# Attention scores in four 64x64 tiles over pairs of PSUM banks, with one bank for value products, ahead of two gated layers

## The diff under test

Each group's scores now fill two PSUM banks instead of one. Bank `a` takes the products of partitions 64a to 64a+63 (every other head). Within a bank the 128 output partitions are two sets of 64 queries (`c`) and the columns hold two heads (`j`), so the eight score matmuls go to four different 64x64 quarters of the array, two times each. The mask matmul becomes two of half the width. The score ring holds two groups rather than three (banks 0 to 3), value products have bank 6 alone, and the transposed probabilities are read in the new order. Value sums are copied from PSUM once per batch (four copies on VectorE); GpSimd copies them from there to the other two slots. All value tiles of the first batch are summed before the loop. The first query tile is loaded in the split form that later ones have, so ScalarE alone copies it; nine idle matmuls, not two, follow its transposes. Loads of gate and value weights stand behind later value windows, and the coefficients are loaded and used later.

```diff
-        def score_bank(g):
-            return psum[:, (0, 1, 3)[g % 3], :].rearrange("p (h c) -> p h c", h=HP)
+        def score_banks(g):
+            at = 2 * (g % 2)
+            return psum[:, at:at + 2, 0:HP // 2 * P].rearrange("p a (j c) -> p a j c", j=HP // 2)
         def o_bank(g):
-            return psum[:, (2, 6)[g % 2], 0:HP * TQ].rearrange("p (h c) -> p h c", h=HP)
+            return psum[:, 6, 0:HP * TQ].rearrange("p (h c) -> p h c", h=HP)
         def bank_number(n):
-            return (4, 5, 2, 6)[n % 4] if n < 2 * len(FIRST_TURNS) else 4 + n % 2
+            return (4, 5, 6, 3)[n % 4] if n < 2 * len(FIRST_TURNS) else 4 + n % 2
-        WEIGHTS_BEHIND = [8, 11, 13, 16, 19]
+        WEIGHTS_BEHIND = [13, 15, 18, 20]
-        START = FIRST_TURNS + [("v", n) for n in range(NTILE - 1)]
+        START = FIRST_TURNS + [("v", n) for n in range(NTILE)]
         def by_parity(kind, b, t):
-            return kind != "v" and (kind, NTILE * b + t) not in FIRST_TURNS
+            return kind == "q" or (kind == "k" and b > 0)
...
+            def spread_value_sums(g):            # GpSimd, for 0 < g % NG < VS
+                pool.wait_ge(vsum_copied, HP * (g // NG + 1))
+                if g >= VS:
+                    pool.wait_ge(o_ready, g - VS + 1)
+                pool.wait_ge(win_ready, g + KS + 1)
+                pool.wait_ge(probs_ready, g + 1)
+                nc.gpsimd.tensor_copy(v_win[TK:KEYS, g % VS, :], v_win[TK:KEYS, (g // NG * NG) % VS, :]
+                                      ).then_inc(vsum_spread, 1)
...
         # VectorE, ahead of the loop
-            take_queries(-1)
             max_and_bias(0)
             max_and_bias(1)
             invert_total(0)
-            for i in range(VS):
-                copy_value_sums(i)
-            take_queries(0)
+            copy_value_sums(0)
...
                 copy_pT(g)
-                if g >= NG and g % NG < VS - 1:
-                    copy_value_sums(g + 1)
...
             def scores(g):
-                if g >= 3:
-                    pe.wait_ge(exp_ready, HP * (g - 2))
+                if g >= 2:
+                    pe.wait_ge(exp_ready, HP * (g - 1))
-                mm(bank[:, :, 0:KEYS], pick[:], masks[:, kind, :].unsqueeze(1).to_broadcast([P, HP, KEYS]),
-                   start=True, stop=False)
-                for h in range(HP):
-                    for a in range(2):
+                for a in range(2):
+                    mm(banks[:, a, :, 0:KEYS], pick[:],
+                       masks[:, kind, :].unsqueeze(1).to_broadcast([P, HP // 2, KEYS]), start=True, stop=False)
+                for j in range(HP // 2):
+                    for a, c in ((0, 0), (1, 1), (0, 1), (1, 0)):
                         side = slice(a * D, (a + 1) * D)
-                        last = mm(bank[side, h, 0:KEYS], q_T[side, g // GT % 2, h, at], k_win[side, g % KS, h, :],
-                                  start=False, stop=(h == HP - 1))
+                        h = c * (HP // 2) + j
+                        last = mm(banks[c * TQ:(c + 1) * TQ, a, j, 0:KEYS], q_T[side, g // GT % 2, h, at],
+                                  k_win[side, g % KS, h, :], start=False, stop=(j == HP // 2 - 1))
...
             def weigh_values(g):
-                if g >= 2:
-                    pe.wait_ge(xl_ready, g - 1)
+                if g >= 1:
+                    pe.wait_ge(xl_ready, g)
...
-                        keep_going(2)
+                        keep_going(9 if half[0] == "q" else 2)
```

More of the change, by code:

```diff
@@ L186, in attention_and_two_layers @@
         k_summed = sem("k_summed")
-        q_copied = [sem(f"q_copied{i}") for i in range(2)]
+        q_copied = sem("q_copied")
         v_summed = sem("v_summed")
         vsum_copied = sem("vsum_copied")
+        vsum_spread = sem("vsum_spread")
         scores_ready = sem("scores_ready")
@@ L262, in halves_at @@
             if g == 0:
-                found += halves("v", NTILE - 1) + halves("q", 1)
+                found += halves("q", 1)
             n, r = divmod(g + 2 * GT - 1, GT)
@@ L301, in keys_copied @@
             return [(k_copied, 3 * t + 2 + r)] + ([(k_odd_copied, t + 1)] if r else [])
-        def queries(n, i, a):
-            return q_T[a * D:(a + 1) * D, n % 2, :, i:TILE:2]
         bank_before = {n: max((i for i in range(n) if bank_number(i) == bank_number(n)), default=None)
@@ L351, in load_weights @@
             def load_weights(n):
[L353 to L357, removed]
+                if n % 2 == 0:
+                    load_gate(n // 2)
                 else:
-                    load_val(n // 3)
+                    load_val(n // 2)
             loads = [(-2 if m < NAT else last_use[tiles[m - NAT]], "tile", m) for m in range(len(tiles))]
@@ L376, in _ @@
                 load_val(i)
+            sp.dma_start(coef[:, 0:4], coef_a.partition_broadcast(P)).then_inc(coef_in, 16)
+            sp.dma_start(coef[:, 4:6], coef_b.partition_broadcast(P)).then_inc(coef_in, 16)
             w2o_rows = w2_out.rearrange("(m p) n -> p m n", p=P)
@@ L465, in cut_low1 @@
                         gv_raw[:, :, ds(j * (2 * P) + u * P, P)], b * FT1 + j * 2 + u, w_in_hi, w_in_lo)
+            def spread_value_sums(g):
[6 more added lines that the diff above has]
+                                      ).then_inc(vsum_spread, 1)
+                pool.wait_ge(vsum_spread, (VS - 1) * (g // NG) + g % NG)
             for g in range(KS):
@@ L479, in _ @@
                     gather_keys(g + KS)
+                if 0 < g % NG < VS:
+                    spread_value_sums(g)
                 if N_G - 3 <= g < N_G - 1:
@@ L540, in take_halves @@
                             act.wait_ge(scores_ready, GT * (n - 1))
-                        nc.scalar.mul(q_T[:, n % 2, :, r:TILE:2], bank, SCALE).then_inc(q_copied[0], 1)
-                    elif kind == "k":
+                        nc.scalar.mul(q_T[:, n % 2, :, r:TILE:2], bank, SCALE).then_inc(q_copied, 1)
+                    else:
                         for i in range(2 if r == 0 else 1):
@@ L545, in take_halves @@
                                            bank[i * D:(i + 1) * D]).then_inc(k_copied, 1)
-                    else:
-                        nc.scalar.mul(queries(t, 0, r), bank[0:D], SCALE).then_inc(q_copied[0], 1)
             def high_x(g):
@@ L563, in exponentials @@
                 for h in range(HP):
-                    nc.scalar.activation(probs[:, g % 3, h, :], score_bank(g)[:, h, 0:KEYS], ACT.Exp,
+                    nc.scalar.activation(probs[:, g % 3, h, :], score_banks(g)[:, h // 2, h % 2, 0:KEYS], ACT.Exp,
                                          bias=bias[:, g % 3, h:h + 1],
@@ L590, in _ @@
             high_x(N_G - 1)
-            act.wait_ge(coef_in, 32)
-            nc.scalar.activation(coef[:, 6:8], coef[:, 4:6], ACT.Abs).then_inc(coef_ready, 1)
             def cut_high1_out(b, j, u):
@@ L698, in _ @@
             act.wait_ge(w2_in_s, 16)
+            act.wait_ge(coef_in, 32)
+            nc.scalar.activation(coef[:, 6:8], coef[:, 4:6], ACT.Abs).then_inc(coef_ready, 1)
             act.wait_ge(coef_ready, 1)
@@ L736, in _ @@
             nc.vector.memset(pT[:], 0.0).then_inc(idle_ready, 1)
[L738 to L745, removed]
             def take_keys(g):
@@ L765, in max_and_bias @@
                     dve.wait_ge(exp_ready, HP * (g - 2))
-                nc.vector.reduce_max(bias[:, g % 3, :], score_bank(g)[:, :, 0:KEYS], AX_X, negate=True
-                                     ).then_inc(bias_ready, 1)
+                nc.vector.reduce_max(bias[:, g % 3, :].rearrange("p (a j) -> p a j", a=2),
+                                     score_banks(g)[:, :, :, 0:KEYS], AX_X, negate=True).then_inc(bias_ready, 1)
             def invert_total(g):
@@ L827, in _ @@
                     low_x(g - 1)
-                    take_queries(g)
                 if g > 0 and g % NG == 0:
@@ L916, in bank_copied @@
                 if kind == "v":
-                    return [(vsum_copied, HP * VS * (b + 1))]
+                    return [(vsum_copied, HP * (b + 1))]
                 if kind == "k":
                     return keys_copied(b, t, r)
-                own = q_copied[0:1] if by_parity(kind, b, t) else q_copied
-                return [(copied, NK * b + 2 * t + r + 1) for copied in own]
+                return [(q_copied, NK * b + 2 * t + r + 1)]
             def use_half(half):
@@ L953, in scores @@
                 i = g % NG
-                pe.wait_ge(q_copied[0], 2 * (g // GT + 1))
-                pe.wait_ge(q_copied[1], 2)
+                pe.wait_ge(q_copied, 2 * (g // GT + 1))
                 pe.wait_ge(win_ready, g + 1)
@@ L958, in scores @@
                     pe.wait_ge(sums_placed, KS * (g // NG) + i + 1)
-                if g >= 3:
-                    pe.wait_ge(exp_ready, HP * (g - 2))
-                bank = score_bank(g)
+                if g >= 2:
+                    pe.wait_ge(exp_ready, HP * (g - 1))
+                banks = score_banks(g)
```

(34 more changed lines are left out.)

## What the kernel has to compute

```python
# q, k, v: (2, 8, 768, 64); block, window = 32, 16
k_sum = k.reshape(B, H, nb, block, D).max(axis=3)
v_sum = v.reshape(B, H, nb, block, D).mean(axis=3)
scores_l = scale * np.matmul(q, k.transpose(0, 1, 3, 2))
mask_l = np.abs(pos[:, None] - pos[None, :]) < window
scores_s = scale * np.einsum('bhsd,bhnd->bhsn', q, k_sum) + np.log(block)
scores_all = np.concatenate([np.where(mask_l, scores_l, -1e9), scores_s], axis=-1)
a = softmax(scores_all)                        # with 1e-9 added to the sum
attn = np.matmul(a, np.concatenate([v, v_sum], axis=2))
x = attn as (1536 tokens, 512)
# layer 1, 512 -> 1536 -> 512
x = (silu(x @ w_gate) * (x @ w_val)) @ w_out
# layer 2, 512 -> 2048 -> 512: a ratio of polynomials as activation
h = x @ w_in
out = (P(h, a) / (Q(abs(h), b) + 1e-6)) @ w_out2
```

## Baseline

| what | before |
|---|---|
| median of three runs | 656.99 us |
| the profiled execution, its own time | 660.16 us |
| the profiled execution, its span | 658.4 us |
| TensorE (PE) busy | 640.1 us, 97% |
| VectorE (DVE) busy | 392.7 us, 60% |
| ScalarE (ACT) busy | 354.5 us, 54% |
| GpSimd (POOL) busy | 357.8 us, 54% |
| granted TensorE clock, 0 to 40 us | 0.91 |
| granted TensorE clock, 60 to 80 us | 0.83 |

### Its profile

How to read it: one execution, slowest core, us unless ns; L and a number is a source line. 1 busy time by engine, 2 the same in 40 slices (tenths; PEclk the granted TensorE clock), 3 DMA queues, 4 the chain that set the end, 5 groups by cost and what they waited for, 6 DMA issues and landing times.

```text
span 658.4 us, 9927 instructions
## 1 busy us (share of the span) xinstructions
PE 640.1 (97%) x3544; PEld 522.2 (79%) x3544; DVE 392.7 (60%) x612; ACT 354.5 (54%) x715; POOL 357.8 (54%) x292
## 2 busy tenths in 40 slices
PE   6798999999999999999999999999999999999997
PEld 3686777888888888888888887888888888888885
DVE  4577664222224222224222239999889888888885
ACT  4486573222223222223222248887788777887774
POOL 3245374444444444444444436777767777677663
PEclk9899799999999999999999999999999999999999
DMA  9889479200000000000000060000010000000001
GB/s 254 167 196 257 127 219 405 108 0 0 0 0 1 0 0 0 0 0 0 0 0 0 0 223 1 2 0 1 0 66 1 0 1 0 31 34 1 1 0 64
DMA packets 55155, 35.59 MB, mean 54 GB/s; under 512 B 36176, under 2 KB 46416, under 8 KB 54608
## 3 DMA queue, kind: packets, MB, share of 16 engines
q1 hardware_dynamic: 55120, 35.13, 18.7%
HBM read 31.98 MB, written 3.15 MB: 53 GB/s over the span
## 4 chain that ended last, share of the span: by engine, by line
PE 91%; DVE 5%; issue 1%; ACT 1%; POOL 1%; DVEq 0%; ACTq 0%; POOLq 0%
PE psum L1029 16%; PE psum L1030 16%; PE psum L1031 16%; PE psum L1105 6%; PE psum L1107 6%; PE psum L1106 6%; PE psum L1003 5%; PE psum L1002 5%; PE psum L1004 5%; PE psum L969 4%; PE psum L991 2%; PE psum L978 2%; PE psum L949 1%; PE psum L963 1%; DVE raw L758 1%
## 5 line engine op out<-in xcount | busy, mean ns | idle before, releaser
L1029 PE MATMUL psum<-xh,w_in 128*128 128x512 f32 (+1 forms) x480 | 187.4, 390 | 1.3 <-POOL w_in L460 1.3
L1030 PE MATMUL psum<-xl,w_in 128*128 128x512 f32 (+1 forms) x480 | 186.8, 389 | 0.0
L1031 PE MATMUL psum<-xh,w_in 128*128 128x512 f32 (+1 forms) x480 | 186.8, 389 | 0.0
L460 POOL TENSOR_TENSOR w_o<-raw,w_o 128x512 fp32r<-128x512 f32 x84 | 108.9, 1297 | 117.3 <-ACT w_o L598 84.7
L805 DVE TENSOR_TENSOR arena<-psum,arena 128x512 f32<-128x512 f32 x36 | 24.9, 691 | 189.8 <-PE psum L1031 189.8
L460 POOL TENSOR_TENSOR w_in<-raw,w_in 128x1024 fp32r<-128x1024 f32 x36 | 86.3, 2396 | 71.9 <-ACT w_in L556 71.9
L1029 PEld LDWEIGHTS psum<-xh,w_in 128*128 128x128 f32 x480 | 90.1, 188 | 20.9 <-POOL w_in L460 1.3
L1031 PEld LDWEIGHTS psum<-xh,w_in 128*128 128x128 f32 x480 | 90.1, 188 | 18.9
L1030 PEld LDWEIGHTS psum<-xl,w_in 128*128 128x128 f32 x480 | 90.1, 188 | 18.4
L598 ACT CAST w_o<-raw 128x512 fp32r (+1 forms) x36 | 22.4, 624 | 125.7 <-PE psum L1004 125.7
L511 POOL TENSOR_TENSOR arena<-arena 128x512 f32<-128x512 f32 x48 | 62.3, 1298 | 44.1 <-ACT arena L671 44.1
(11 more groups left out here) (82 smaller groups left out, 1036.9 us busy)
## 6 DMA issues: line engine op xcount, KB each, us to landing
arena<-in_v SPq DMA_DIRECT2D x24, 192.0 KB, 4.2
arena<-in_moe_w_in SPq DMA_DIRECT2D x1, 4096.0 KB, 15.6
raw<-in_moe_w_gate SPq DMA_DIRECT2D x3, 1024.0 KB, 6.9
raw<-in_moe_w_val SPq DMA_DIRECT2D x3, 1024.0 KB, 8.0
raw<-in_moe_w_out SPq DMA_DIRECT2D x1, 3072.0 KB, 11.1
out<-raw SPq DMA_DIRECT2D x12, 256.0 KB, 2.2
arena<-in_k SPq DMA_DIRECT2D x4, 512.0 KB, 5.5
raw<-in_moe_w_out SPq DMA_DIRECT2D x4, 512.0 KB, 6.1
```

The source lines that it names most:

```text
L460: nc.gpsimd.tensor_tensor(dst[LO], src, dst[HI].bitcast(F32), ALU.subtract).then_inc(lo_done, 1)
L1029: mm(bank, wh, xh[:, m, tok], start=(m == 0), stop=False)
L1030: mm(bank, wh, xl[:, m, tok], start=False, stop=False)
L1031: last = mm(bank, wl, xh[:, m, tok], start=False, stop=(m == KT - 1))
```

## Measured

Change in run time: -0.85%.

The change brought the time to 651.49 us (median of four runs, 650.42 to 651.74) against 657.27 us before (four runs): 5.8 us less. The ratio is 0.9915, 95% interval 0.9901 to 0.9928, so 4.7 to 6.5 us. The range of the prediction, 645 to 654.5 us, holds it; the 8 us of the forecast were more than came.

What follows compares the result with a forecast made beforehand. TensorE was taken to set the end, so what counts is how much sooner the 24 attention groups finish. Savings of 2.4 + 1.5 + 3.5 + 1 - 0.5, about 8 us, gave 649 us, range 645 to 654.5.

Steps and rivals of the forecast that it cites:

- Scores: Score matmuls on all four array quarters: 1.04 to about 0.6 us a group; about 12 TensorE-full groups at 0.3 us give 3.5 us.
- Quiet groups: Groups without turned keys or queries: the 2.37 us loop through ScalarE and VectorE holds no scores, so the gain is nothing.
- The start: Before the first value products: fewer value-sum copies save about 2.4 us; fewer query copies and more idle matmuls about 1.5 us.
- Second batch: At the second batch of value sums: eight copies leave VectorE, saving about 1 us.
- Ring of two, one value bank, GpSimd's copies: Attention loop: the smaller score ring, single value bank and copies on GpSimd add about 0.5 us of waits.
- The way to slower: Quarters do not overlap: scores take about twice 1.04 us, costing 15 us in some 15 full groups; about 667 us; slower 0.06.
- the 2.62 us: A pause in the profile before that no engine explains; it may stay or move, counted as 0.

## Review

### Why the prediction was right, and which step was mis-sized

The main cause of the 5.8 us is the use of four 64x64 quarters by the scores. With the scores put back on two quarters and all else as after the change, the kernel took 655.84 us against 651.49 us, and its ratio to the kernel before was 0.9989, against 0.9915: 4.4 to 4.9 us of the gain belong to the quarters, and everything else in the change together gave about 0.7 us (0.1 to 1.4 us by the interval of that ratio).

**Scores: 1.04 us would become about 0.6 us, with a gain only in groups that also turn tiles, some 12 groups at 0.3 us, 3.5 us.** Right. A group's scores took 0.64 us. From the first value products to those of group 14, a stretch with fourteen groups' scores, that saved 3.4 us, of 0.40 x 14 = 5.6 us by which TensorE's own work shrank. With two quarters and a bank for each side the scores still took 1.04 us, so the second bank alone does not do it; four quarters within one bank were not tried. "TensorEngine Tiling (Array Packing)" of the Trainium skill, section Tiling Modes, says that tiles operate independently. The trace agrees in part: four quarters against two made the sixteen records 1.6 times, not twice, as fast (1.04 / 0.64).

**Quiet groups gain nothing, because the loop of value products, ScalarE's copy, VectorE's subtraction and VectorE's copy of the probabilities holds no scores.** Nearly right: their mean spacing went from 2.38 us with two quarters to 2.33 us with four, and after the change TensorE waits there for VectorE's copy.

**The start: eight fewer copies of value sums save 2.4 us, and fewer query copies with more idle matmuls 1.5 us.** This is the step that failed. The work ahead of the first value products did end much earlier: TensorE had finished the fourth group's scores at 20.5 us. But then it stood for 6.72 us until value window 0 had landed, and the products began at 27.21 us, against 29.25 us before. Behind the pause matmuls ran slower (value products 1.12 us in place of 0.69 us, mean granted clock 0.83 from 20 to 40 us, against 0.91 before), so the second value products came at 31.57 us against 32.06 us: of 3.9 us forecast, 0.5 us was left. Even that came from the faster scores: with nothing but the scores put back on two quarters the second value products came at 32.80 us, so without the quarters the start lost 0.7 us in place of gaining 3.9 us. The prediction read VectorE as the last wait at the start and did not ask when the data of the next step lands. The windows' loads were queued behind key and query tiles whose slots come free with the value sums, and by summing the third value tile early the change itself put a third such tile ahead of them; in the kernel before, the copies and the slower scores ended after that landing and hid it. Loading the first three windows ahead of those tiles gained nothing in the kernel before (657.05 us) and 4.1 us by the ratios, 5.1 us by the medians, in the kernel after (646.41 us), with the pause gone and the clock at 1.00 from 20 to 40 us. So the lost part of the start was DMA order.

**Second batch: eight copies leave VectorE, about 1 us.** Right: with the twelve copies put back, four groups around the second batch took 12.18 us against 10.83 us, 1.35 us more. The whole kernel became only 1.2 us slower, which is not clear of noise; at the start those copies fitted nearly into the wait for the window, and the first value products came 0.5 us later.

**Ring of two, one value bank, GpSimd's copies: 0.5 us of waits.** Not measured by themselves. With ring, bank and copies as after but scores on two quarters the kernel was not slower than before (655.84 us), and from the value products of group 14 to the first gate matmul it took 16.4 us, as in the kernel before with early loads; so any cost of theirs is small.

**The way to slower, quarters that do not overlap,** did not come: it was excluded by the 0.64 us.

The sum was 8 us, with 3.9 us of it at the start. Read by the first gate matmul the change gave 4.8 us: it came at 83.65 us, against 88.46 us in the kernel before with early loads, whose profile has no pause like the 2.62 us. Of these the quarters gave 4.6 us (88.25 us with two, 83.65 us with four) and the second batch about 1.0 us, and the start took 0.7 us back. The medians say 5.8 us, within 4.7 to 6.5 us. The quarters gave 1.1 us more than the 3.5 us counted: besides the 3.4 us of the full groups about 0.4 us each came ahead of the first value products, in the quiet groups and on the step to the first gate matmul. So the range held partly by luck: a start that fell 4.6 us short was made up in part by quarters that were worth more than counted.

### What to carry to other kernels

When a wait is removed, ask what the next step needs and when its data lands: a transfer that was hidden behind the old wait may be the next limit, and in a queue served in order it may stand behind loads that wait for something else. Price a faster matmul group by group, only where its engine is not already waiting in a loop that does not contain it. A load that waits for nothing belongs ahead of loads that wait.

### What the runs showed of the hardware

Matmuls on 64 rows and 64 columns take less time together when they go to all four quarters: sixteen records of 64x120 took 1.04 us on two quarters, whether these wrote one PSUM bank or two, and 0.64 us on four, with two banks.

A pause can cost more than its length: after TensorE had stood for 6.72 us the matmuls that follow ran at about half speed (value products 1.12 us, transposes of four 1.12 us in place of 0.66 us), until about 32 us. The granted clock from 27.2 to 31.5 us was 0.50, the lower of its two levels (1.2 of 2.4 GHz), and from 33.3 to 40 us it was 1.00.

A wait for a DMA can stand in the trace as "issue", with no engine or transfer named: the 6.72 us were shown to be a transfer only by moving the load.
